# Batch 0 of a fused attention and two-MLP kernel: two heads in one operation, weight splits moved, idle bf16 matmuls added, first matmuls early

### What does this kernel compute?

```python
def _attn_ref(q, k, v):                      # 4 batches, 8 heads, 576 positions, head size 64
    q_d, k_d, v_d = (means over groups of 4 positions)
    out_d = softmax(scale * q_d k_d^T) v_d;  out_up = np.repeat(out_d, 4, axis=2)
    scores = np.where(abs(i - j) < 4, scale * q k^T, -1e9)
    return out_up + softmax(scores) v
def _moe_ref(x, w_in, w_out):                # 2304 tokens, 512 -> 2048 -> 512
    h = x @ w_in
    return (h * np.cos(h)) @ w_out
def _moe2_ref(x, w_gate, w_val, w_out, rms_g):   # 512 -> 1536 -> 512
    xn = x / rms * rms_g
    return (silu(xn @ w_gate) * (xn @ w_val)) @ w_out
```

### What was edited?

In batch 0 VectorE, ScalarE and GpSimd treat both heads of a pair in one operation; ScalarE also takes the bias of the downsampled exponentials and the copies of their transposes from VectorE. Eight weight units instead of sixteen are split in batch 0; for the others ScalarE makes the high parts and GpSimd the low parts in chunk 0. TensorE issues matmuls on a zeroed bf16 tile whose result nobody reads: 20 at the start, 8 after each pair's scores, 8 before each pair's values. The first three units' `up` products with x of pairs 0 to 2 are issued around the last pair's transposes; only those with pair 3 stay in chunk 0.

```diff
-UP = 4
+UP = 2
 U_EARLY = UP * PAIRS
+WARM = 8
...
                 load_values(Wide, 0, j - 1)
-                load_group(w1, j - 1, GU * (j - 1), j - 1)
+            if j == 1 or j == PAIRS - 1:
+                load_group(w1, j // 2, GU * (j // 2), j // 2)
         load_values(Wide, 0, PAIRS - 1)
-        for g in range(PAIRS - 1, 2 * BANK // GU):
+        for g in range(UP * PAIRS // GU, 2 * BANK // GU):
...
+        g.memset(warm[:, :], 0.0).then_inc(warm_set, 1)
...
+        def unit_low(u):
+            bank, i = divmod(u, BANK)
             raw, hi, lo = raw_of(bank, i), part_of(bank, i, 0), part_of(bank, i, 1)
-            hold(pool, group_in[order // GU], 16)
-            if hi_here:
-                g.tensor_tensor(hi, raw, ones[:, 0:1].to_broadcast([P, 512]), ALU.mult).then_inc(unit_hi, 1)
-            hold(pool, unit_hi, order + 1)
+            hold(pool, unit_hi, u + 1)
             g.tensor_tensor(lo, raw, hi.bitcast(F32), ALU.subtract).then_inc(unit_ready, 1)
-            hold(pool, unit_ready, order + 1)
+            hold(pool, unit_ready, u + 1)
+        def normalise_both(j):
+            hold(pool, recip_ready, 2 * j + 2)
+            p = Wide.prob[j][:, :, 0:TP, :]
+            g.tensor_tensor(p, p, recip[:, :, 0:TP].unsqueeze(3).to_broadcast([P, 2, TP, WIN]), ALU.mult).then_inc(local_probs, 2)
+            hold(pool, local_probs, 2 * j + 2)
+            p = Wide.probd[j][0:QT]
+            g.tensor_tensor(p, p, recip[0:QT, :, TP:TP + 2].unsqueeze(3).to_broadcast([QT, 2, 2, SD]), ALU.mult).then_inc(probs_ready, 2)
+            hold(pool, probs_ready, 2 * j + 2)
+        value_sums(Wide, 0, 0)
         for j in range(PAIRS):
-            value_sums(Wide, 0, j)
-            normalise(Wide, 0, j, 0)
-            normalise(Wide, 0, j, 1)
+            if j + 1 < PAIRS:
+                value_sums(Wide, 0, j + 1)
+            normalise_both(j)
             for u in range(UP * j, UP * j + UP):
-                split_unit(u, u, hi_here=False)
-        def batch(b, units=(0,) * PAIRS):
+                unit_low(u)
+        def batch(b, units=((0, 0),) * PAIRS):
...
+                ahead, after = units[j]
                 value_sums(Narrow, b, j)
+                for u in range(first, first + ahead):
+                    unit_low(u)
                 normalise(Narrow, b, j, 0)
                 normalise(Narrow, b, j, 1)
-                for u in range(first, first + units[j]):
-                    split_unit(u, u)
-                first += units[j]
+                for u in range(first + ahead, first + ahead + after):
+                    unit_low(u)
+                first += ahead + after
...
-        batch(1, (5, 5, 5, 1))
+        batch(1, ((3, 3), (6, 4), (6, 2), (0, 0)))
...
+            act.wait_ge(dmax_ready, 2 * n + s + 1)
+            a.activation(dbias[0:QT, s, :], dmax[0:QT, s, :], ACT.Copy, scale=-SCALE_D).then_inc(dbias_ready, 1)
...
+        def unit_high(u):
+            act.wait_ge(group_in[u // GU], 16)
+            a.activation(part_of(u // BANK, u % BANK, 0), raw_of(u // BANK, u % BANK), ACT.Copy).then_inc(unit_hi, 1)
...
-        for j in range(PAIRS):
-            exps(Wide, 0, j, 0)
-            if j >= 2:
-                copy_down(Wide, 0, j - 2)
-            if j >= 1:
-                copy_pt(Wide, 0, j - 1, 0)
-            if j >= 1:
-                copy_pt(Wide, 0, j - 1, 1)
-            exps(Wide, 0, j, 1)
-            for u in range(UP * j, UP * j + UP):
-                act.wait_ge(group_in[u // GU], 16)
-                a.activation(part_of(u // BANK, u % BANK, 0), raw_of(u // BANK, u % BANK), ACT.Copy).then_inc(unit_hi, 1)
-        copy_down(Wide, 0, PAIRS - 2)
-        copy_pt(Wide, 0, PAIRS - 1, 0)
-        copy_pt(Wide, 0, PAIRS - 1, 1)
+        def exp_of_both(j):
+            act.wait_ge(diff_ready, 2 * j + 2)
+            p = Wide.prob[j][:, :, 0:TP, :]
+            a.activation(p, p, ACT.Exp, scale=SCALE).then_inc(exp_local, 2)
+        def exp_of_down_both(j):
+            act.wait_ge(dmax_ready, 2 * j + 2)
+            a.activation(dbias[0:QT], dmax[0:QT], ACT.Copy, scale=-SCALE_D).then_inc(dbias_ready, 2)
+            act.wait_ge(dbias_ready, 2 * j + 2)
+            if j >= Wide.lag:
+                act.wait_ge(pv_done, j - Wide.lag + 1)
+            for s in range(2):
+                for t in range(2):
+                    ins = a.activation(Wide.probd[j][0:QT, s, t, :], Wide.sd[s][:, t * SD:t * SD + SD], ACT.Exp,
+                                       scale=SCALE_D, bias=dbias[0:QT, s, t:t + 1],
+                                       accum_out=sums[0:QT, s, TP + t:TP + t + 1])
+                ins.then_inc(exp_down, 1)
+        def copy_both(j, s):
+            copy_pt(Wide, 0, j, s)
+            a.activation(Wide.probd[j][0:QT, s].rearrange("p a b -> p (a b)"), Wide.ptd, ACT.Copy).then_inc(ptd_copied, 1)
...
+                if isinstance(c, int) and c == 0:
+                    for u in range(U_EARLY + 2 * f, min(U_EARLY + 2 * f + 2, U1)):
+                        unit_high(u)
...
-        split_x(0, True, range(KT - 1))
+        for j in range(PAIRS):
+            exp_of_both(j)
+            if j >= 1:
+                copy_both(j - 1, 0)
+                copy_both(j - 1, 1)
+            exp_of_down_both(j)
+            if j == PAIRS - 1:
+                split_x(0, True, range(j - 2, j - 1))
+            if j >= 1:
+                copy_down(Wide, 0, j - 1)
+            for u in range(UP * j, UP * j + UP):
+                unit_high(u)
+            if j == 2:
+                split_x(0, True, range(j - 2, j - 1))
+        split_x(0, True, range(PAIRS - 2, PAIRS - 1))
+        copy_both(PAIRS - 1, 0)
+        copy_both(PAIRS - 1, 1)
         copy_down(Wide, 0, PAIRS - 1)
         split_x(0, True, range(KT - 1, KT))
-        with act.Fori(0, ACH) as c:
+        cosines(0, True)
+        split_x(1, True)
+        squares(0)
+        with act.Fori(1, ACH) as c:
...
-            dve.wait_ge(dmax_ready, u + 1)
-            v.tensor_scalar(dbias[0:QT, s, :], dmax[0:QT, s, :], -SCALE_D, None, ALU.mult).then_inc(dbias_ready, 1)
...
+        def less_max_both(j):
+            sl = ps[:, 0:2, 0:TP * WIN].rearrange("p s (t k) -> p s t k", k=WIN)
+            prob = Wide.prob[j]
+            dve.wait_ge(local_scores, 2 * j + 2)
+            v.tensor_reduce(lmax[:, :, :], sl, axis=AX.X, op=ALU.max).then_inc(lmax_ready, 2)
+            if j >= Wide.lag:
+                dve.wait_ge(pv_done, j - Wide.lag + 1)
+            v.memset(prob[:, :, TP, :], 0.0)
+            dve.wait_ge(lmax_ready, 2 * j + 2)
+            v.tensor_tensor(prob[:, :, 0:TP, :], sl, lmax[:, :, :].unsqueeze(3).to_broadcast([P, 2, TP, WIN]), ALU.subtract).then_inc(diff_ready, 2)
+            dve.wait_ge(down_scores, 2 * j + 2)
+            v.tensor_reduce(dmax[0:QT, :, :], ps[0:QT, 2:4, 0:2 * SD].rearrange("p s (t k) -> p s t k", k=SD), axis=AX.X, op=ALU.max).then_inc(dmax_ready, 2)
+        def sum_up_both(j):
+            dve.wait_ge(exp_local, 2 * j + 2)
+            v.tensor_reduce(sums[:, :, 0:TP], Wide.prob[j][:, :, 0:TP, :], axis=AX.X, op=ALU.add).then_inc(sums_ready, 2)
+            dve.wait_ge(sums_ready, 4 * j + 2)
+            dve.wait_ge(exp_down, 2 * j + 2)
+            v.tensor_scalar(sums[:, :, :], sums[:, :, :], 1e-9, None, ALU.add).then_inc(sums_ready, 2)
+            dve.wait_ge(sums_ready, 4 * j + 4)
+            if j:
+                dve.wait_ge(probs_ready, 2 * j)
+            v.reciprocal(recip[:, :, :], sums[:, :, :]).then_inc(recip_ready, 2)
...
-        split_x(0, range(KT - 1))
+        down_qk(Wide, 0, 0)
+        for j in range(PAIRS):
+            less_max_both(j)
+            if j + 1 < PAIRS:
+                down_qk(Wide, 0, j + 1)
+            if j >= 2:
+                add_up(Wide, 0, j - 2)
+            if j == PAIRS - 1:
+                split_x(0, range(1))
+            sum_up_both(j)
+        split_x(0, range(1, KT - 2))
+        add_up(Wide, 0, PAIRS - 2)
+        split_x(0, range(KT - 2, KT - 1))
...
+        def keep_warm(count, bank=5, width=224):
+            for _ in range(count):
+                t_.matmul(ps[:, bank, 512 - width:512], warm[:, 0:P], warm[:, 0:width], start=True, stop=True, skip_group_check=True)
...
+        def first_up(f, k):
+            if f == 0:
+                pe.wait_ge(xlo_ready, k + 1)
+            if k == 0:
+                pe.wait_ge(unit_ready, 2 * f + 1)
+            w_hi, w_lo = (w_part(2 * f, part)[:, k * P:k * P + P] for part in range(2))
+            return three(HB[f], w_hi, w_lo, xs[:, 0, k, :], xs[:, 1, k, :], k == 0, k == KT - 1)
+        pe.wait_ge(warm_set, 1)
+        keep_warm(20)
+        pe.wait_ge(setup_dve, 3)
+        pe.wait_ge(zeroed, 3)
+        for j in range(PAIRS):
+            local(Wide, 0, j, 0)
+            local(Wide, 0, j, 1)
+            downsampled(Wide, 0, j, 0)
+            downsampled(Wide, 0, j, 1)
+            keep_warm(WARM)
+            if j >= 1:
```

(62 more changed lines are left out.)

### Where does the old version spend its time?

One profiled execution on the slowest core, in us unless ns is written; L12 is line 12 of the kernel. 1 busy time (PEld: TensorE's weight loads), 2 busy tenths in 40 slices (PEclk: granted clock), 3 DMA queues, 4 the chain that ended last, 5 costly groups with the idle time before them and its releaser, 6 DMA issues.

```text
span 972.3 us, 17493 instructions
## 1 busy us (share of the span) xinstructions
PE 951.9 (98%) x6104; PEld 848.5 (87%) x6104; DVE 591.2 (61%) x1225; ACT 411.0 (42%) x889; POOL 308.9 (32%) x366
## 2 busy tenths in 40 slices
PE   7899999999999999999999999999999999999998
PEld 5678888888888899999989988899899899999997
DVE  6668777776876675675768554445644456544344
ACT  4435445544644454454544433334422234433232
POOL 5948873221422165486474220011200002000000
PEclk9999999999999999999999999999999999999999
DMA  9622211111111134354345665555565555575631
GB/s 290 219 71 99 79 54 54 54 53 54 53 55 53 50 128 150 130 195 169 140 161 185 261 210 148 152 157 159 146 217 151 152 161 162 154 227 162 163 98 65
DMA packets 66173, 132.31 MB, mean 136 GB/s; under 512 B 7088, under 2 KB 7216, under 8 KB 66096
## 3 DMA queue, kind: packets, MB, share of 16 engines
q1 hardware_dynamic: 66096, 131.27, 42.8%
HBM read 104.50 MB, written 26.74 MB: 135 GB/s over the span
## 4 chain that ended last, share of the span: by engine, by line
PE 91%; POOL 3%; DVE 2%; issue 1%; ACT 1%; DMA 1%; SPq 0%; POOLq 0%; ACTq 0%; DVEq 0%
PE ps L1268 28%; PE ps L1270 27%; PE ps L1269 27%; POOL W L519 2%; PE ps L1187 1%; PE ps L1204 1%; PE ps L1342 1%; PE ps L1245 1%; PE ps L1221 1%; PE ps L1237 1%; DMA qk<-qk 1%; PE ps L1224 1%; DVE xs L960 0%; POOL vg_more L493 0%; POOL prob L505 0%
## 5 line engine op out<-in xcount | busy, mean ns | idle before, releaser
L1268 PE MATMUL ps<-xo,wu 128*128 128x384 f32 x504 | 168.7, 335 | 1.5 <-DVE gate_a L1090 1.5
L1269 PE MATMUL ps<-xo,wu 128*128 128x384 f32 x504 | 169.9, 337 | 0.0
L1270 PE MATMUL ps<-xo,wu 128*128 128x384 f32 x504 | 169.4, 336 | 0.0
L1268 PE MATMUL ps<-xs,W 128*128 128x384 f32 x384 | 134.6, 350 | 0.9 <-DVE xs L960 0.9
L1270 PE MATMUL ps<-xs,W 128*128 128x384 f32 x384 | 130.5, 340 | 0.0
L1269 PE MATMUL ps<-xs,W 128*128 128x384 f32 x384 | 130.1, 339 | 0.0
L1268 PE MATMUL ps<-W,ring 128*128 128x512 f32 x288 | 116.4, 404 | 0.1
L1270 PE MATMUL ps<-W,ring 128*128 128x512 f32 x288 | 113.4, 394 | 0.0
L1269 PE MATMUL ps<-W,ring 128*128 128x512 f32 x288 | 113.2, 393 | 0.0
L751 ACT ACTIVATE ub<-ub,consts 128x384 f32<-128x384 f32 x96 | 59.1, 616 | 104.9 <-DVE ub L1049 104.2
L1268 PEld LDWEIGHTS ps<-xo,wu 128*128 128x128 f32 x504 | 94.7, 188 | 8.2 <-DVE gate_a L1090 1.8
(11 more groups left out here) (132 smaller groups left out, 1730.4 us busy)
## 6 DMA issues: line engine op xcount, KB each, us to landing
wu<-wsplit SPq DMA_DIRECT2D x252, 256.0 KB, 2.8
wsplit<-wp SPq DMA_DIRECT2D x84, 256.0 KB, 2.0
W_raw<-w SPq DMA_DIRECT2D x8, 1024.0 KB, 14.6
qk<-qk SPq DMA_DIRECT2D x14, 576.0 KB, 4.2
gv<-wgv SPq DMA_DIRECT2D x12, 512.0 KB, 3.7
vw<-vwin SPq DMA_DIRECT2D x14, 384.0 KB, 3.2
out<-XY SPq DMA_DIRECT2D x18, 256.0 KB, 3.6
vg<-vgrp SPq DMA_DIRECT2D x26, 144.0 KB
```

The costliest lines, as they stand in the source:

```text
L1268: t_.matmul(dst, a_lo, b_hi, start=first, stop=False, skip_group_check=True)
L1269: t_.matmul(dst, a_hi, b_lo, start=False, stop=False, skip_group_check=True)
L1270: return t_.matmul(dst, a_hi, b_hi, start=False, stop=last, skip_group_check=True)
```

### How fast was the old version?

| what | value |
|---|---|
| median of three runs | 972.2 us |
| profiled execution, its span | 972.3 us |
| TensorE busy over the span | 951.9 us (98%) |
| VectorE, ScalarE, GpSimd busy | 591.2, 411.0, 308.9 us |
| granted TensorE clock, all 40 slices | 9 (tenths, 9 is 90% or more) |

### Faster or slower?

Run time went up by 1.6%.

| kernel | median us | runs | range us |
|---|---|---|---|
| before | 972.27 | 4 | 971.89 to 972.72 |
| after | 987.83 | 4 | 987.17 to 989.76 |

The change made the kernel slower: the ratio is 1.0156, 95% interval 1.0144 to 1.0168, 15.6 us in medians. The profiled execution of after has a span of 985.3 us, 13.0 us over the 972.3 us of before. That is less than 15.6 because both profiles are single executions: the one of after was its fastest (987.17 us), and later executions of before that took 972.1 to 972.4 us had spans of 970.3 to 970.6 us, so its profiled one was some 2 us slower than its median.

A forecast was written before the change was run, and what follows sets the result against it. TensorE was taken as full over most of the span, with a loop of about 10 us a pair binding the prologue. Gains of 3.5 and 5 us summed to 8.5 us, to 963.7 us; predicted 963.5 us, range 956 to 976.

The forecast's parts named there:

- the sum of gains: Prologue: 3.5 us from an earlier start of pair 3's products plus 5 us from moved first products, 8.5 us in all.
- GpSimd sets the end of batch 0: Prologue: GpSimd needs 11 us per pair of heads; without two of four low parts 8.4 us, no longer ending last.
- The loop through transposes, copies, exponentials and normalising: Prologue: both heads' transposes, ScalarE copies, four downsampled exponentials, sums and joint normalising take about 10 us a pair and bind.
- The idle matmuls hold the higher speed for most of batch 0: Prologue: bf16 matmuls keep TensorE fast; four equal matmuls took 1.23 us there and 0.71 us under the dense stream.
- Pair 3's products start at 55.5 us: End of prologue: first matmul with pair 3 starts near 55.5 instead of 59.1 us, 3.5 us gained.
- 48 us for the last normalised pair: Prologue: first normalised pair near 18 us, last near 48 us.
- 5 and 3 us: After the last normalised pair: 5 us for interleaved first products, transposes and values, 3 us for x of pair 3.
- Only 9 of 36 first products are left: After pair 3's start: 27 moved products cost 4.6 us at full speed, ran largely at half speed; 5 us comes back.
- The strongest other side: Prologue: clock not held, TensorE limits at nearly 16 us a pair, about 981 us; slower by over 0.2% had 0.18.
- 12 us of TensorE's own work a pair: Prologue, in the strongest other side: TensorE's own work per pair, beside 2.6 us of idle matmuls, needing nearly 16 us.

### Why the prediction missed: low parts in front of the normalising, and half clock in batch 0

Forecast were 963.5 us (the sum of gains was 8.5 us); measured were 987.8, 15.6 us more than before.

The main cause, 10.3 of the 15.6 us, is a term that the sum did not have. Eight weight splits left batch 0 and came to chunk 0, and there their order on GpSimd decides: in each of pairs 1 and 2 of the next batch, six low parts stood between the value sums and the normalising. They wait for high parts that ScalarE makes two a step (a step is one slice of the first MLP's hidden layer), so GpSimd was still on them when the reciprocals were ready, and TensorE waited 6.2 us in two pieces for the normalised probabilities (none of that before) and went on at half clock (0.57 and 0.55 granted in the stretches behind). With only the counts of low parts ahead of and behind the normalising changed, from ((3, 3), (6, 4), (6, 2), (0, 0)) to ((3, 5), (0, 8), (0, 8), (0, 0)), the kernel took 977.5 us, 10.3 us less. The prediction stopped at the start of chunk 0 and counted the moved work as free. That step failed: in the right order it is nearly free (1.3 us lost from step 6 to step 12), in the order of the change that stretch was 10.6 us longer than before. Putting all of it behind the normalising of pairs 1 and 2 and changing nothing for pair 0 is not enough: with (0, 10) and (0, 8) there TensorE waited 5.3 us for the low part of the unit that it needed next, and the kernel took 982.6 us (six runs, 977.5 to 986.9).

The second cause is half clock in batch 0, worth about 9 us; it is the third point below.

Point by point:

- *GpSimd sets the end of batch 0 and, with two low parts fewer, no longer does.* Right: in front of the joint normalising it now idles 13.9 us, where it had 4.6.
- *The loop through transposes, copies, exponentials and normalising needs about 10 us a pair and binds.* At full clock a pair took less, 8.4 and 8.9 us in the kernel with further idle matmuls between 8 and 18 us. With the change it took 12.7 and 13.0 us, and TensorE was busy for 21.04 of the 22 us from 18 to 40: the engine itself was the limit, and not the loop.
- *The idle matmuls hold the higher speed for most of batch 0.* This step failed. The granted clock fell to half just before 18 us, after TensorE had waited 1.70 us for the first pair's normalising and 0.96 us for a copy of ScalarE between 14.4 and 17.9 us, and came back only past 41 us, though TensorE was busy for 21.04 of the 22 us from 18 to 40. With further idle matmuls in the gaps before 18 us the granted clock was 0.93 from 17 to 42 us, pair 3's first matmul came at 54.2 us instead of 59.25, and the kernel took 978.8 us, 9.0 us less (nine runs, 975.3 to 983.8). As they stand, the idle matmuls are worth nothing: without any of them it took 986.0 us.
- *Pair 3's products start at 55.5 us, 3.5 us gained.* It was 59.25 us, nothing gained. TensorE at half clock gave back what GpSimd had freed. In the sum itself, 48 us for the last normalised pair, 5 and 3 us give 56 and not 55.5; measured were 50.3, 6.2 and 2.8 us.
- *Only 9 of 36 first products are left, another 5 us.* The 27 did run early, but the term was too large: 9 of them had stood ahead of pair 3 before the change as well, and the other 18 took 4.5 us behind it (9 at 0.32 us, 9 at 0.17 us). With them gone TensorE had nothing to do for 2.8 us before pair 3, the clock fell again, and steps 0 to 2 with the next batch's scores ran at half clock until about 75.8 us; step 3 was 2.3 us later than before the change instead of earlier. With 42 idle matmuls in that wait the clock stayed, 4.2 us came back by step 3, and 2.5 us at the end (985.3 us); even so the stretch from pair 3's first matmul to step 3 was only 2.1 us shorter than before the change (15.8 against 17.9 us), not 5.
- *The strongest other side: the clock is not held, TensorE is the limit at nearly 16 us a pair, 981 us.* That half came true for two of the pairs, at about 13 us each. Its 12 us of TensorE's own work a pair were too many: the timeline of before adds up to 10.6 us, and of after to about 9.5, as eight downsampled products of two heads in a row take 1.24 us at half clock and four of one head took 1.23. Half clock in batch 0 is worth 5.0 us at pair 3's first matmul and 9.0 us in the medians. The rest of the loss was outside what it considered.

The Trainium skill, page "TensorE: Matmul & The Clock Gate", section "HAM oscillation — how this bites in real kernels", describes a kernel in which each wait drops the clock again, so that its cost is paid many times. The trace agrees: four falls of the granted clock in the first 131 us of after, each behind a wait or gaps.

With both repairs, the low parts dealt out anew and the further idle matmuls before 18 us, the kernel took 972.7 us, equal to before. Why it isn't faster is only partly open. In its profile pair 3's first matmul starts at 55.86 us, 3.25 us earlier than before the change, so the first term of the forecast (3.5 us) came; the second (5 us) did not. The clock is down again from 60 to 70 us (0.50), behind the same 2.8 us wait for pair 3, and a lead of 3.6 us at step 0 is 2.4 us at step 3 and 0.7 us at step 12. A kernel with that wait filled as well was not run; what the 1.2 us lost between steps 6 and 8 are due to was not tested.

### What carries over to other kernels?

When work is moved off a bounding stretch, look at the place where it lands, in the order of its engine: what is queued behind it there, and what it waits for itself. A cheap operation put in front of a critical one passes its own wait on.

In this kernel idle matmuls paid where they filled a wait ahead of a fall of the clock (9.0 us for those before 18 us, 2.5 us for those in front of pair 3). The 76 of the change, which left these waits open, bought nothing (987.8 us with them, 986.0 without). Moving work away from in front of a wait lengthened the wait (0.87 to 2.81 us) and dropped the clock for what followed.

### What did the runs show of the hardware?

- In these traces a fall of the clock outlasted its wait by far: behind 2.8 us of idle time TensorE ran at half clock from about 58.8 us (0.88 granted from 58 to 59 us) to about 75.8 us (0.59 from 75 to 76), busy all the while from 59.25 us on. In the kernel before, the same products ran at half speed from 54.96 us (0.32 us apart), stood still for 0.87 us before 59.11, and were at full speed (0.17 us apart) from 63.1 us on. What makes the difference was not tested.
- The granted clock of a profile is not to be trusted before its first change. In the kernel before, and in the one without idle matmuls, it reads 1.00 from 5 to 59 us, while three transposes take 0.90 us and four downsampled products 1.23 us, as they do where it reads 0.50 (0.87 and 1.23 us); at full speed they take 0.49 to 0.55 and 0.71 us. The Trainium skill, page "TensorE: Matmul & The Clock Gate", section "Seeing it yourself", warns that clock events in traces were seen to be unreliable; these rows agree. Two rows of before:

```profile
5.00:59.00 54.00, 46.59 (x473) 37.08 (x473) 39.23 (x111) 26.20 (x74) 42.53 (x50) 1.00 0.66 216
...
13.52 0.90 PE L1221 MATMUL ps<-ident,prob 128*128 128x128 f32 x3
```

- Downsampled products of two heads, which lie on different 64 partitions, overlap on TensorE when they are issued in a row: eight took 0.72 us at full clock and 1.24 at half (444 ns each, first start to last 0.8 us), four of one head 0.71 and 1.23.
- A joint operation over two heads saved little: on GpSimd 1.28 + 1.15 us for two heads against 2 x (0.72 + 0.66) us, 0.3 us a pair beside the gaps.
